# The seed and levels of the first three triangular inverses in two halves of the heads, with a new order of GpSimd's low parts, of x's first rows and of w_in2's pieces

## The diff under test

`shares(g)` cuts the 16 heads into two halves (4 of the 8 pairs each) for the inverses of chunks 0, 1 and 2, and only for them. The second half of T, X and X-transposed goes to PSUM banks 5, 6 and 7, which the experts use later. For these chunks each step of "seed", "t" and "g" is issued, evicted and signalled half by half, with as many matmuls as before and twice as many evictions of half the width; the counts of `e_x`, `p_x`, `e_xt`, `p_xt`, `e_t` and `p_t` are doubled everywhere. Beside that GpSimd makes `rl_b` in the step "yt" instead of "r", the last hidden chunk's high and low parts (`hh`, `hl` of m = 5) are made in the step "rv" of the chunk instead of in "x2" (all units but the last), "xs" of unit 0 moves from step 0 of g = 2 to step 14 of g = 1, the last pieces of w_in2 are cut one per step up to step 10, and the first three chunks of the experts' output weights are loaded at ("h", 5, 0) instead of ("h", 4, 0) and split in "rv" of chunk 3.

```diff
...
 TT = NT // PB
 LEVELS = (2, 4, 8, 16, 32)
 NL = len(LEVELS)
+EARLY = 3
 NX = NL + 2
 LAG = 2
 GT = 3
...
             return u * CH + (m if kind == "x2" else M1 + m)
         CUT_AT = [(-1, i) for i in range(10, 16)] + [(g, i) for g in range(2) for i in (1, 3, 5, 7, 9, 11)]
-        CUT_AT += [(2, i) for i in (0, 1, 1, 2, 3, 3, 4, 5, 5, 6, 7, 8)]
+        CUT_AT += [(2, i) for i in (0, 1, 1, 2, 3, 4, 5, 6, 7, 8, 9, 10)]
         assert len(CUT_AT) == len(PIECES)
+        def shares(g):
+            return (slice(0, NPP // 2), slice(NPP // 2, NPP)) if g < EARLY else (slice(0, NPP),)
+        SECOND = {P_T: 5, P_X: 6, P_XT: 7}
+        def of_share(bk, i):
+            return bk if i == 0 else SECOND[bk]
+        def upto(n, g, i):
+            return 2 * n + 2 // len(shares(g)) * (i + 1)
         def first(g):
             return g % NCH == 0
         def last(g):
             return g % NCH == NCH - 1
+        def unit_of(g):
+            return (g - 1) // 2 - 1 if g % 2 and g >= 3 else None
         def ends(g):
...
                 for i, (kind, k) in enumerate(PREP):
                     if g + 1 < NS:
                         run(kind, g + 1, k)
-                    if (g, i) == (2, 0):
-                        run("xs", 0, 0)
                     for step in SLOT[i].split():
                         if step in CHAIN and not (step in ("s", "sum", "decay") and last(g)):
                             run(step, g, 0)
...
                     for piece, at in enumerate(CUT_AT):
                         if at == (g, i):
                             run("cut", 0, piece)
+                    if (g, i) == (1, 14):
+                        run("xs", 0, 0)
                 if u >= 0 and g % 2:
                     run("store", u, 0)
             for portion in PORTIONS:
...
                     sp.wait_ge(lo_cut, NARROW)
                     for n in range(RAW["w_in2"]):
                         load_raw(NARROW + n)
-                if (kind, g, x) == ("h", 0, (4, 0)):
+                if (kind, g, x) == ("h", 0, (5, 0)):
                     sp.wait_ge(lo_cut, len(PIECES))
                     for n in range(WS):
                         load_chunk(n)
...
                 if kind == "n":
                     pool.wait_ge(n_ok, g + 1)
                     pool.tensor_tensor(nf[:, :, :], nf[:, :, :], wide(eye), ALU.add).then_inc(a_ok, 1)
-                if kind == "r":
+                if kind == "yt":
                     pool.wait_ge(rf_ok, g + 1)
                     pool.tensor_tensor(rl_b[:, :, :], rf[:, :, :], t_b[:, :, :], ALU.subtract).then_inc(rl_ok, 1)
                 if kind == "cut":
                     name, k, at = PIECES[x]
                     pool.wait_ge(hi_cut, x + 1)
                     pool.tensor_tensor(w_lo[name][:, k, at], staged(x), w_hi[name][:, k, at], ALU.subtract).then_inc(lo_cut, 1)
-                if (kind, g, x) == ("h", 0, (5, 2)):
+                if (kind, g) == ("rv", 3):
                     for n in range(WS):
                         low_chunk(n)
                 if kind == "h" and x[1] == 0 and x[0] > 0:
                     low_h(g, x[0] - 1)
-                if kind == "x2" and x[0] == 0:
+                if kind == "rv" and unit_of(g) is not None:
+                    low_h(unit_of(g), M1 - 1)
+                if (kind, g, x[0] if kind == "x2" else 0) == ("x2", UNITS - 1, 0):
                     low_h(g, M1 - 1)
                 if kind == "up":
                     n = g * M2 + x[0]
...
         @block.tensor
         def _(pe):
-            def tiles(bk, lhs, rhs, n=C, start="each", passes_on=False):
+            def tiles(bk, lhs, rhs, n=C, start="each", passes_on=False, pairs=slice(0, NPP)):
                 o, final = pt(bk), None
-                for pp in range(NPP):
+                for pp in range(pairs.start, pairs.stop):
                     for rr in HALF:
-                        fresh = start == "each" or (start == "first" and pp == 0)
+                        fresh = start == "each" or (start == "first" and pp == pairs.start)
                         final = nc.tensor.matmul(o[rr, pp, 0:n], lhs[rr, pp, :], rhs[rr, pp, 0:n], start=fresh,
                                                  stop=not passes_on, skip_group_check=start != "each")
                 return final
...
                     final.then_inc(p_n, 1)
                 if kind == "seed":
                     pe.wait_ge(x0_ok, g + 1)
-                    pe.wait_ge(e_x, NX * g)
+                    pe.wait_ge(e_x, 2 * NX * g)
                     pe.wait_ge(e_yt, g)
-                    tiles(P_X, xt_b, eyes(eye_b), start="first").then_inc(p_x, 1)
-                    tiles(P_XT, eyes(eye_b), xt_b, start="first")
+                    for i, pps in enumerate(shares(g)):
+                        tiles(of_share(P_X, i), xt_b, eyes(eye_b), start="first", pairs=pps).then_inc(p_x, 2 // len(shares(g)))
+                    for i, pps in enumerate(shares(g)):
+                        tiles(of_share(P_XT, i), eyes(eye_b), xt_b, start="first", pairs=pps)
                 if kind == "t":
                     pe.wait_ge(n_ok, g + 1)
-                    pe.wait_ge(e_x, NX * g + 1 + k)
-                    tiles(P_T, n_b, x_b).then_inc(p_t, 1)
+                    for i, pps in enumerate(shares(g)):
+                        pe.wait_ge(e_x, upto(NX * g + k, g, i))
+                        tiles(of_share(P_T, i), n_b, x_b, pairs=pps).then_inc(p_t, 2 // len(shares(g)))
                 if kind == "g":
-                    pe.wait_ge(e_t, NL * g + k + 1)
-                    pe.wait_ge(e_xt, NL * g + k)
-                    if k < NL - 1:
-                        tiles(P_X, xt_b, t_b, start="none").then_inc(p_x, 1)
-                    tiles(P_XT, t_b, xt_b, start="none").then_inc(p_xt, 1)
+                    for i, pps in enumerate(shares(g)):
+                        pe.wait_ge(e_t, upto(NL * g + k, g, i))
+                        pe.wait_ge(e_xt, upto(NL * g + k - 1, g, i) if k else 2 * NL * g)
+                        if k < NL - 1:
+                            tiles(of_share(P_X, i), xt_b, t_b, start="none", pairs=pps).then_inc(p_x, 2 // len(shares(g)))
+                        tiles(of_share(P_XT, i), t_b, xt_b, start="none", pairs=pps).then_inc(p_xt, 2 // len(shares(g)))
...
                     act.wait_ge(e_n, g + 1)
                     copy(n_b[:, :, :], nf[:, :, :]).then_inc(n_ok, 1)
                 if kind == "seed":
-                    act.wait_ge(p_x, NX * g + 1)
-                    copy(x_b[:, :, :], pt(P_X)).then_inc(e_x, 1)
+                    for i, pps in enumerate(shares(g)):
+                        act.wait_ge(p_x, upto(NX * g, g, i))
+                        copy(x_b[:, pps, :], pt(of_share(P_X, i))[:, pps, :]).then_inc(e_x, 2 // len(shares(g)))
                 if kind == "g":
                     if x < NL - 1:
-                        act.wait_ge(p_x, NX * g + 2 + x)
-                        copy(x_b[:, :, :], pt(P_X)).then_inc(e_x, 1)
-                    act.wait_ge(p_xt, NL * g + x + 1)
-                    copy(xt_b[:, :, :], pt(P_XT)).then_inc(e_xt, 1)
+                        for i, pps in enumerate(shares(g)):
+                            act.wait_ge(p_x, upto(NX * g + 1 + x, g, i))
+                            copy(x_b[:, pps, :], pt(of_share(P_X, i))[:, pps, :]).then_inc(e_x, 2 // len(shares(g)))
+                    for i, pps in enumerate(shares(g)):
+                        act.wait_ge(p_xt, upto(NL * g + x, g, i))
+                        copy(xt_b[:, pps, :], pt(of_share(P_XT, i))[:, pps, :]).then_inc(e_xt, 2 // len(shares(g)))
...
                 if kind == "bt":
                     act.wait_ge(p_bt, g + 1)
                     for h in range(2):
...
                     for k in range(KT):
                         rows = PB if k < 2 else REST
                         copy(x_hi[0:rows, k, :], x_t[0:rows, k, :]).then_inc(xh_ok, 1)
+                if kind == "rv" and unit_of(g) is not None:
+                    high_h(unit_of(g), M1 - 1)
+                if (kind, g) == ("rv", 3):
+                    for n in range(WS):
+                        high_chunk(n)
                 if kind in ("h", "x2", "up", "down"):
                     experts(kind, g, *x)
...
                 if kind == "h" and j == 0:
                     if m > 0:
                         high_h(u, m - 1)
-                    if (u, m) == (0, 5):
-                        for n in range(WS):
-                            high_chunk(n)
                     act.wait_ge(p1, u * (3 * M1) + 3 * m + 1)
                     act.wait_ge(hl_ok, max(u * M1 + m + 1 - HR, 0))
                     copy(h_t[:, (u * M1 + m) % HR, :], bank[P_E[3 * m % 3]][:, 0:NT]).then_inc(e1c, 1)
                 if kind == "x2":
-                    if m == 0:
+                    if (u, m) == (UNITS - 1, 0):
                         high_h(u, M1 - 1)
                     if m == M1 - 1:
                         for t in range(KT):
...
```

(20 more changed lines are left out.)

## What the kernel has to compute

```python
for t in range(S):                       # B, H, S, D = 4, 8, 768, 40
    y[:, :, t] = einsum('bhd,bhde->bhe', r_t, state)
    Sa = einsum('bhde,bhe->bhd', state, a_t)
    state = state * w_t[:, :, None, :] - einsum('bhd,bhe->bhde', Sa, b_t) + einsum('bhd,bhe->bhde', v_t, k_t)
x = y.transpose(0, 2, 1, 3).reshape(B * S, H * D)
h = maximum(maximum(x @ w1, x @ w2), x @ w3)     # w1, w2, w3: 320 x 768
x2 = h @ w_out                                   # 768 x 320
h2 = x2 @ w_in                                   # 320 x 2048
out = (h2 * tanh(softplus(h2))) @ w_out2         # 2048 x 320
```

## The kernel as it stood

| | |
|---|---|
| time, median of 3 | 1195.17 us (1194.83 to 1197.04) |
| time of the profiled execution | 1199.68 us, span 1198.0 us |
| TensorE busy over the span | 1140.5 us, 95% |
| VectorE, ScalarE, GpSimd busy | 555.7, 611.7, 624.4 us |
| us 0 to 20: TensorE busy, granted clock | 13.14 us, 0.84 |
| us 20 to 40 | 15.56 us, 0.57 |
| us 40 to 60 | 13.93 us, 0.86 |
| us 60 to 80 | 15.64 us, 0.97 |
| us 80 to 100 | 13.82 us, 0.74 |
| us 100 to 120 | 17.09 us, 0.91 |
| us 120 to 140 | 17.23 us, 1.00 |
| us 140 to 160 | 18.63 us, 1.00 |
| us 300 to 400 | 97.94 of 100 us, 1.00 |

### Its profile

The page is one execution under the profiler, slowest core; times in us unless marked ns, Lnnn a source line. Parts: engine busy times, 40 slices in busy tenths (PEclk is TensorE's granted clock), DMA queues, the critical chain, the costliest instruction groups (busy, mean ns, idle before and its releaser), DMA issues.

```text
span 1198.0 us, 50439 instructions
## 1 busy us (share of the span) xinstructions
PE 1140.5 (95%) x22388; PEld 1071.2 (89%) x22388; DVE 555.7 (46%) x962; ACT 611.7 (51%) x1492; POOL 624.4 (52%) x703
## 2 busy tenths in 40 slices
PE   6777899999999999999999999999999999999998
PEld 6667899999999999998999899999999999999897
DVE  5664534634544544553553463464454454453120
ACT  2544565356456355455545436535645545545534
POOL 6543756357257246446356435625725734634746
PEclk7788999999999999999999999999999999999999
DMA  5434434133242333333332314413323233311212
GB/s 149 131 94 121 115 105 115 42 103 104 57 112 80 85 96 86 93 89 81 100 91 76 97 51 110 116 44 103 93 67 108 80 89 94 84 53 50 82 52 67
DMA packets 111065, 106.79 MB, mean 89 GB/s; under 512 B 51713, under 2 KB 93953, under 8 KB 110849
## 3 DMA queue, kind: packets, MB, share of 16 engines
q1 hardware_dynamic: 110848, 103.56, 31.2%
HBM read 95.65 MB, written 3.93 MB: 83 GB/s over the span
## 4 chain that ended last, share of the span: by engine, by line
PE 85%; DVE 6%; POOL 4%; issue 2%; ACT 2%; DMA 1%; SPq 0%; DVEq 0%; ACTq 0%; POOLq 0%
PE bank L617 34%; PE bank L485 19%; PE bank L665 14%; PE bank L502 3%; PE bank L644 3%; PE bank L509 3%; PE bank L525 2%; PE bank L591 2%; PE bank L563 2%; DVE t_b L866 2%; POOL x_b L447 1%; PE bank L515 1%; POOL hl L468 1%; DVE rvu L888 1%; DMA room<-wi 1%
## 5 line engine op out<-in xcount | busy, mean ns | idle before, releaser
L472 POOL TENSOR_TENSOR wl<-room,wh 128x320 fp32r<-128x320 f32 x264 | 232.2, 883 | 35.3 <-ACT wh L695 32.3
L462 POOL TENSOR_TENSOR gl<-room,gh 128x256 fp32r<-128x256 f32 x192 | 147.6, 771 | 132.4 <-ACT room L792 131.6
L866 DVE TENSOR_TENSOR t_b<-bank,level 128x512 bf16<-128x512 f32 x120 | 82.6, 688 | 240.3 <-PE bank L485 240.2
L695 ACT ACTIVATE wh<-room 128x320 fp32r<-128x320 f32 x264 | 123.9, 470 | 117.5 <-PE bank L665 47.4
L468 POOL TENSOR_TENSOR hl<-room,hh 128x256 fp32r<-128x256 f32 x72 | 66.0, 917 | 213.6 <-ACT hh L695 213.6
L695 ACT ACTIVATE x_b<-bank 128x512 bf16<-128x512 f32 x120 | 71.7, 598 | 147.8 <-PE bank L485 147.1
L792 ACT ACTIVATE gh<-bank 128x256 fp32r<-128x256 f32 x192 | 73.8, 384 | 101.0 <-PE bank L617 100.3
L617 PE MATMUL bank<-x_hi,w_hi 128*128 128x256 f32 x648 | 119.2, 292 | 5.3 <-issue 3.9
L665 PE MATMUL bank<-wh,gh 128*128 128x320 f32 x384 | 121.9, 317 | 0.0
L931 DVE TENSOR_TENSOR room<-bank,room 128x256 f32<-128x256 f32 x144 | 60.9, 423 | 125.7 <-PE bank L617 112.7
L665 PE MATMUL bank<-wl,gh 128*128 128x320 f32 x384 | 118.3, 308 | 0.0
(11 more groups left out here) (124 smaller groups left out, 2670.7 us busy)
## 6 DMA issues: line engine op xcount, KB each, us to landing
room<-wo SPq DMA_DIRECT2D x264, 160.0 KB, 2.3
st<-bk SPq DMA_DIRECT2D x24, 512.0 KB, 4.8
dec<-wdec SPq DMA_DIRECT2D x24, 260.0 KB, 3.6
ak<-a_in SPq DMA_DIRECT2D x48, 128.0 KB, 4.3
r<-rv_in SPq DMA_DIRECT2D x24, 256.0 KB, 2.7
v<-rv_in SPq DMA_DIRECT2D x24, 256.0 KB, 3.1
tv<-vt_in SPq DMA_DIRECT2D x48, 80.0 KB, 2.7
vu<-vt_in SPq DMA_DIRECT2D x48, 80.0 KB, 2.6
```

The source lines that it names most:

```text
L462: pool.tensor_tensor(gl[:, n % M2 % GT, :], gr[:, n % GR, :], gh[:, n % M2 % GT, :], ALU.subtract).then_inc(gl_ok, 1)
L472: pool.tensor_tensor(wl[:, n % WS, :], wr[:, n % WR, :], wh[:, n % WS, :], ALU.subtract).then_inc(wl_ok, 1)
L695: return nc.scalar.activation(o, i, ACT.Copy, scale=scale)
L866: nc.vector.tensor_tensor(t_b[:, :, :], pt(P_T), wide(level_mask[x]), ALU.mult).then_inc(e_t, 1)
```

## On the chip

The edit saved 1.4% of the run time.

The changed kernel took 1179.6 us (median of four runs, 1179.01 to 1181.64) against 1196.11 us of the kernel before on the same chip: a ratio of 0.9863, 95% interval 0.9843 to 0.9884, so 16.5 us faster. The profiled execution took 1179.01 us with a span of 1177.3 us. On a second chip the same kernel came out at 0.9860 (0.9831 to 0.9889).

The account below looks back on a forecast made before the run. TensorE was taken to bound the kernel, mostly waiting before us 160. Savings of 11, 3, 4 and 1 us made 19, less some 2 us for new waits: 17 us, so 1178 us, 8 times in 10 between 1168 and 1188.

Parts of the forecast that it names:

- The halves: Inverses of chunks 0 to 2: TensorE works on one half while the other is evicted; 11 of 18.4 us saved.
- 18.4 us of waiting for the mask and the copy: TensorE's waits before us 160: 10.0 us for VectorE's mask and 8.4 us for ScalarE's copy.
- neither VectorE nor ScalarE is full there: First three inverses: two narrower evictions cost both engines more in sum than one wide one, but neither is full.
- x's first rows: Ahead of the first experts' matmul: splitting them two steps earlier saves 3 of 3.9 us of waiting.
- GpSimd's low parts: At x2: no longer behind `rl_b` and the last `hl`; 4 of 6.9 us of waiting for `wl` gone.
- The pieces of w_in2: Last pieces of w_in2, in chunk 2's steps: the prediction names no gain for them.
- The clock and the losses: Stretches from us 20 and us 80: denser TensorE may lift the clock, 1 us; waits appearing elsewhere, some 2 us off.

## Review

### Why the time was right and its sum was not

The main cause of the 16.5 us is the new order of work on ScalarE and GpSimd, not the work in halves. With the halves taken out and all else left, the kernel still stood at 0.9884 and 0.9910 of the kernel before, on two chips; with the halves alone it stood at 0.9987 (0.9970 to 1.0003). In what follows the mask is VectorE's product that makes `t_b` in each level, the copy is ScalarE's eviction into `x_b`, and TensorE waits for both.

**The halves: forecast 11 us, measured 2.5 to 5.1 us in the changed kernel and 1.6 us (0.0013 of 1200 us) alone.** This is the term that was mis-sized, and for two reasons that could have been looked for beforehand. First, the forecast counted 18.4 us of waiting for the mask and the copy over us 0 to 160, but the inverses that are cut end at us 97.64; up to there the two waits made 7.9 and 5.7 us, and the other 4.8 us lay behind, 4.1 us of it in chunk 3's inverse, which stays whole. Second, the forecast took it that neither VectorE nor ScalarE is full there. That step failed for VectorE. With all else as changed, putting the halves in cut the wait for ScalarE's copy from 6.4 to 2.0 us (6.5 to 2.0 us in a second pair of profiles), but the wait for the mask only from 8.4 to 7.5 us (8.4 to 6.2 us). VectorE was busy 63.25 of 98.59 us without halves and 66.41 of 93.64 us with them; the mask of 0.69 us became a pair of 0.72 to 0.76 us, and 2.3 of the 3.2 us more are scans of the chain that took up to 2.23 instead of 1.24 us. VectorE's timeline in chunk 0 of the changed kernel (start, length, what, idle time before) shows a scan in the mask's way:

```profile
16.31 0.76 DVE L898 TENSOR_TENSOR t_b<-bank,level 128x256 bf16<-128x256 f32 x2 [1.24 <-PE bank L507]
18.31 0.76 DVE L898 TENSOR_TENSOR t_b<-bank,level 128x256 bf16<-128x256 f32 x2 [1.24 <-PE bank L507]
19.66 2.08 DVE L865 TENSOR_TENSOR_SCAN suf<-dec,one 128x520 f32<-128x520 f32 x1
21.66 0.72 DVE L898 TENSOR_TENSOR t_b<-bank,level 128x256 bf16<-128x256 f32 x2
```

Where VectorE stood idle ahead of the mask, a level fell from 2.91 to 2.00 us (20.33 less 17.42 before, 18.31 less 16.31 now). Where the mask had to stand behind a scan, the level took 3.35 us (21.66 less 18.31) against 2.91 us before, and the next one, also behind a scan, 2.43 against 2.90 us. From the first mask to the last, the levels of chunk 0 took 8.87 to 9.78 us in the seven profiles with halves, against 11.62 to 11.80 us in the three without; those of chunk 1 took 12.51 to 14.31 against 12.35 to 12.75 us, and those of chunk 2 13.07 to 14.17 against 12.73 to 13.43 us, but for the one profile in which VectorE's second scan was kept apart from GpSimd's scaling, with 11.56 and 12.60 us. So the halves shortened the levels of chunk 0, and not those of chunks 1 and 2, where the chain runs beside them.

**x's first rows: forecast 3 us, measured 4.7 us, by the intervals of the two ratios with about 4 us each way.** These rows are split into high and low parts ahead of the experts' first matmul. With the split alone put back two steps later the kernel took 1187.37 us, 0.9902 of the kernel before against 0.9863: TensorE stood 3.9 us ahead of the first experts' matmul, against 0.2 us, and behind that wait the granted clock was 0.50 for 5 us, the lower of its two levels; the forecast had the wait and not the clock behind it. In the profile the stretch of chunk 3's inverse, in which the experts begin, took 54.23 us instead of 45.08 us (46.24 us in a second profile).

**GpSimd's low parts: forecast 4 us, measured 6.2 us, likewise with about 4 us each way.** With the old order alone put back the kernel took 1189.95 us, 0.9915 of the kernel before: TensorE waited 6.2 us past us 160 for `wl`, the low parts of the experts' output weights, in nine units, against nothing in the changed kernel, and the stretch of the inverses of chunks 4 to 22 took 908.76 instead of 898.88 us (902.60 us in a second profile). `rl_b` and `hl` ahead of the first `wl` of x2 bring this wait back whole; the forecast had left 2.9 of its 6.9 us in place without a row that said so.

**The pieces of w_in2: forecast nothing, measured 4.0 us, not clear of the noise by times.** With two pieces per step again in three steps the kernel took 1185.13 us against 1181.12 us of the changed kernel on that chip, and TensorE waited 4.3 instead of 1.1 us for the mask and the copy in chunk 3's inverse, because ScalarE stood up to 3.09 us for a piece that had not landed. In the kernel before these waits were 4.1 us, which the forecast had counted for the halves: waits that did go, given to the wrong part of the change.

**The clock and the losses.** The forecast gave the clock 1 us and took off 2 us for new waits. The clock up to chunk 3's mask was 0.79 before, 0.83 and 0.84 without halves, and 0.81 to 0.91 in the profiles with them; so the halves go with a higher clock as a rule but don't secure it, and it moves by itself from run to run: the two profiles of the changed kernel had 0.89 and 0.87 there. New waits did come: up to chunk 3's mask TensorE's waits for all but the mask and the copy rose by 2.9 us (from 12.0 to 14.9 us), of which 1.9 us stand in a profile without halves too. One of them is for `rl_b`, the residue's low part that GpSimd makes, 2.2 us against 0.7 us before. The worths above are measured on whole kernels, so they hold such losses and the clock already.

Undone one at a time the four parts sum to 17.4 to 20.0 us, more than the 16.5 us, within what the intervals allow. One part's worth also depends on another: with x's first rows late the stretch of chunk 3 took 54.23 us with the new order of the pieces, and 54.05 us (the kernel before) and 54.65 us (the halves alone) with the old. The total came out right by luck: the halves, with the clock and the losses, were counted at 10 us and are worth 2.5 to 5.1 us, and that overcount of 4.9 to 7.5 us met undercounts of the three orders (1.7, 2.2 and up to 4.0 us). That the scans stand in the mask's way is seen in the trace; with the one scan shortened to 1.24 us the kernel's time did not change measurably, so what else holds the halves back stays open.

### What to carry to other kernels

Before a wait is counted as saved, cut the trace at the stage that the change acts on: a window that reaches into the next stage gives its waits to the wrong part. Working in halves hid the eviction here where the evicting engine stood idle ahead of it (a level of 2.91 us became 2.00 us), and bought little where a long instruction of another task stood ahead of it on the same engine. In a kernel where all engines follow one list, look first at what an engine stands for (here ScalarE for a transfer, GpSimd for a residue) and what urgent work stands behind it: moving such steps to another place in the list gave more here than the finer pipeline.

### What the runs showed of the hardware

VectorE's scan of 128x520 took 1.24 us when it began ahead of GpSimd's scaling of 128x512, and 2.23 us when GpSimd began 0.04 us earlier. The timeline of the kernel before, beside the inverse of chunk 1 (start, length, what),

```profile
54.03 1.24 DVE L840 TENSOR_TENSOR_SCAN cum<-dec,one 128x520 f32<-128x520 f32 x1
54.05 2.20 POOL L415 TENSOR_TENSOR st<-st,suf 128x512 f32<-128x512 f32 x1
```

and of the changed kernel at the same place:

```profile
52.36 1.18 POOL L435 TENSOR_TENSOR st<-st,suf 128x512 f32<-128x512 f32 x1
52.40 2.23 DVE L871 TENSOR_TENSOR_SCAN cum<-dec,one 128x520 f32<-128x520 f32 x1
```

Whoever began first kept its own length (1.24 or 1.18 us), and the other was longer by about a microsecond. The Trainium skill, page "SBUF — State Buffer", section "Who interferes with whom", says that a VectorE instruction with two inputs in SBUF contends with a GpSimd instruction that reads SBUF, since its second input comes through the shared read interface, that the shared port pair is an exclusive lock, and that issue order decides who blocks; the trace agrees, with the later one ending 0.98 us after the first in one order (54.05 + 2.20 against 54.03 + 1.24) and 1.09 us in the other (52.40 + 2.23 against 52.36 + 1.18), 0.20 and 0.15 us less than its own length alone. Beside the inverses of chunks 1 and 2 the scan was the earlier one before and the later one in the changed kernel; with GpSimd made to wait for it, it took 1.24 us in all of chunks 0 to 3, and the kernel's time did not change measurably.
